# Pooled attention with a mixing layer: the order of loads and splits, the grouping of the values products, and the place of the score scale

## What was changed

- SP queue: the queries to come are loaded between the transfers of set 1 of the batch before (`move(i - 1, 1 - p, 1)`) and those of set 0 (`move(i, p, 0)`), keys and then values behind these; before, values, keys and queries all stood behind both sets. `moe_U` is loaded in the first batch rather than ahead of it.
- GpSimd cuts both heads' queries and then both heads' keys; before, keys and queries of A and then of B. `q_sum` has one buffer per head, and `q_scaled` is gone.
- Values products: three pieces of three key tiles for each set. Set 0: behind tile 8 and, in the next batch, tiles 0 and 1. Set 1: behind tiles 3, 5 and 6 (before, four pieces behind 2, 3, 4 and 5). The output's turn moves from tile 6 to tile 7.
- The scale is no longer multiplied into the queries but given to the exponentials (`scale=SCALE`). The bias is then the negated, scaled maximum: the last reduction becomes a `scalar_tensor_tensor` that takes the larger of the two part maxima and multiplies it by `scales`, a 128 x 1 tile of `-SCALE`.

The first batch's splits, which use `q_sum` and need no scale any more, and the declarations of `q_sum` are left out of the diff.

```diff
@@ -130,13 +129,12 @@
...
             ORDER = [*range(LATE_KTS, NKT), *range(LATE_KTS)]
-            PIECES = [(0, 1), (1, 3), (3, 6), (6, 9)]
-            EARLY_DONE = 1
-            W0_AT = {7: 0, 8: 1}
-            W0_AFTER = {0: 2, 1: 3}
-            W1_AT = {2: 0, 3: 1, 4: 2, 5: 3}
-            COPY_AT = {2: 0, 6: 1}
-            TURN_AT = 6
+            PIECES = [(0, 3), (3, 6), (6, 9)]
+            W0_AT = {8: 0}
+            W0_AFTER = {0: 1, 1: 2}
+            W1_AT = {3: 0, 5: 1, 6: 2}
+            COPY_AT = {2: 0, 7: 1}
+            TURN_AT = 7
             MID = NQT - 1
@@ -212,26 +210,35 @@
...
                     load_q(x, 1)
+                for x in range(2):
                     sp.wait_ge(k_cut[x], 1)
                     load_k(x, 1)
-                sp.dma_start(u_ab[:, :, :, :], moe_U).then_inc(u_in, 16)
 
...
                     i = 2 * m + p
+                    ahead = not (isinstance(i, int) and i >= PAIRS - 2)
                     if not first:
                         move(i - 1, 1 - p, 1)
+                    if ahead and not first:
+                        for x in range(2):
+                            sp.wait_ge(q_added[x], i + 2)
+                            load_q(x, i + 2)
                     move(i, p, 0)
+                    if first:
+                        for x in range(2):
+                            sp.wait_ge(q_added[x], i + 2)
+                            load_q(x, i + 2)
+                    if ahead:
+                        for x in range(2):
+                            sp.wait_ge(k_cut[x], i + 2)
+                            load_k(x, i + 2)
                     if not last:
...
                             load_v(x, i + 1, 1 - p)
-                    if not (isinstance(i, int) and i >= PAIRS - 2):
-                        for x in range(2):
-                            sp.wait_ge(k_cut[x], i + 2)
-                            load_k(x, i + 2)
-                            sp.wait_ge(q_added[x], i + 2)
-                            load_q(x, i + 2)
+                    if first:
+                        sp.dma_start(u_ab[:, :, :, :], moe_U).then_inc(u_in, 16)
 
@@ -244,14 +251,14 @@
...
                 nc.gpsimd.memset(ones[:, :], 1.0).then_inc(pool_step, 1)
-                nc.gpsimd.memset(scales[:, :], SCALE).then_inc(pool_step, 1)
+                nc.gpsimd.memset(scales[:, :], -SCALE).then_inc(pool_step, 1)
                 pool.wait_ge(pool_step, 3)
...
                 pool.wait_ge(q_in[1], 16)
-                nc.gpsimd.tensor_tensor(q_scaled[:, :], q_raw[1][:, 0, :], q_raw[1][:, 1, :], ALU.add
+                nc.gpsimd.tensor_tensor(q_sum[1][:, :], q_raw[1][:, 0, :], q_raw[1][:, 1, :], ALU.add
                                         ).then_inc(q_added[1], 1)
@@ -270,16 +277,13 @@
...
                     at = slice(x * HALF, x * HALF + SQ)
-                    nc.gpsimd.tensor_tensor(q_sum[:, :], q_raw[x][:, 0, :], q_raw[x][:, 1, :], ALU.add
+                    nc.gpsimd.tensor_tensor(q_sum[x][:, :], q_raw[x][:, 0, :], q_raw[x][:, 1, :], ALU.add
                                             ).then_inc(q_added[x], 1)
                     pool.wait_ge(q_added[x], j + 1)
-                    nc.gpsimd.tensor_tensor(q_scaled[:, :], q_sum[:, :], scales[:, :].broadcast_to([P, SQ]), ALU.mult
-                                            ).then_inc(q_step, 1)
-                    pool.wait_ge(q_step, 2 * (j - 1) + x + 1)
-                    nc.gpsimd.tensor_tensor(qT[x][p][0][:, at], q_scaled[:, :], ones[:, :].broadcast_to([P, SQ]),
+                    nc.gpsimd.tensor_tensor(qT[x][p][0][:, at], q_sum[x][:, :], ones[:, :].broadcast_to([P, SQ]),
                                             ALU.mult).then_inc(q_hi[x], 1)
                     pool.wait_ge(q_hi[x], j + 1)
-                    nc.gpsimd.tensor_tensor(qT[x][p][1][:, at], q_scaled[:, :], qT[x][p][0][:, at].bitcast(F32),
+                    nc.gpsimd.tensor_tensor(qT[x][p][1][:, at], q_sum[x][:, :], qT[x][p][0][:, at].bitcast(F32),
                                             ALU.subtract).then_inc(q_cut[x], 1)
@@ -291,10 +295,14 @@
...
                         pool.wait_ge(scores_full, 3 * tiles(i, 0))
+                    pool.wait_ge(k_cut[1], i + 1)
                     for x in range(2):
+                        cut_queries(x, i + 1, 1 - p)
+                    for x in range(2):
+                        pool.wait_ge(q_cut[x], i + 2)
+                        if x:
+                            pool.wait_ge(k_cut[0], i + 2)
                         cut_keys(x, i + 1, 1 - p)
-                        pool.wait_ge(k_cut[x], i + 2)
-                        cut_queries(x, i + 1, 1 - p)
 
@@ -360,7 +368,7 @@
...
                                            skip_group_check=True)
-                    if piece == EARLY_DONE:
+                    if piece == 0:
                         mm.then_inc(early_used, 1)
@@ -416,18 +424,15 @@
...
                 pe.wait_ge(probs_late, NQT * PAIRS)
-                for t in range(0, 3):
-                    mix_low(pe, 0, t)
                 for piece in W0_AFTER.values():
                     values(PAIRS // 2 - 1, 1, 0, piece)
-                for t in range(3, 5):
+                for t in range(0, 2):
                     mix_low(pe, 0, t)
                 pe.wait_ge(out_copied, 2 * PAIRS - 1)
-                for piece in range(EARLY_DONE + 1):
-                    values(PAIRS // 2 - 1, 1, 1, piece)
-                for t in range(5, NQT):
+                values(PAIRS // 2 - 1, 1, 1, 0)
+                for t in range(2, NQT):
                     mix_low(pe, 0, t)
-                for piece in range(EARLY_DONE + 1, len(PIECES)):
+                for piece in range(1, len(PIECES)):
                     values(PAIRS // 2 - 1, 1, 1, piece)
@@ -444,10 +449,10 @@
...
                     nc.scalar.activation(probs[t % 3][:, LATE * C3:S].rearrange("p (c n) -> p c n", c=3 - LATE), ps_early,
-                                         ACT.Exp, bias=neg_max[:, t:t + 1], accum_out=row_sum[:, p, 0, t:t + 1]
+                                         ACT.Exp, bias=neg_max[:, t:t + 1], scale=SCALE, accum_out=row_sum[:, p, 0, t:t + 1]
                                          ).then_inc(probs_early, 1)
                     nc.scalar.activation(probs[t % 3][:, 0:LATE * C3].rearrange("p (c n) -> p c n", c=LATE),
-                                         late_bank(p, t), ACT.Exp, bias=neg_max[:, t:t + 1],
+                                         late_bank(p, t), ACT.Exp, bias=neg_max[:, t:t + 1], scale=SCALE,
                                          accum_out=row_sum[:, p, 1, t:t + 1]).then_inc(probs_late, 1)
@@ -503,8 +507,9 @@
...
                     dve.wait_ge(max_part, 2 * tiles(i, t) + 2)
-                    nc.vector.tensor_reduce(neg_max[:, t:t + 1], part_max[:, t, :], AX_X, ALU.max,
-                                            negate=True).then_inc(max_ready, 1)
+                    nc.vector.scalar_tensor_tensor(out=neg_max[:, t:t + 1], in0=part_max[:, t, 0:1],
+                                                   scalar=part_max[:, t, 1:2], in1=scales[:, :], op0=ALU.max,
+                                                   op1=ALU.mult).then_inc(max_ready, 1)
 
@@ -566,8 +570,6 @@
...
                             normalise(i - 1)
-                        if t == (TURN_AT + 2) % NQT and not first:
-                            normalise_halves(i - 1)
                         if t < MID:
@@ -575,6 +577,8 @@
...
                             invert(i - 1, 1 - p)
+                        if t == TURN_AT + 1 and not first:
+                            normalise_halves(i - 1)
 
```

More of the change, by code:

```diff
@@ L89, in pooled_attention_mixer @@
             q_raw = [sb(f"q_raw{x}", [P, 2, SQ]) for x in "AB"]
-            q_sum, q_scaled = sb("q_sum", [P, SQ]), sb("q_scaled", [P, SQ])
+            q_sum = [sb(f"q_sum{x}", [P, SQ]) for x in "AB"]
             kT = [[sb(f"kT{x}{p}", [P, S], F32R) for p in range(2)] for x in "AB"]
@@ L115, in pooled_attention_mixer @@
             q_added = [sem(f"q_added{x}") for x in "AB"]
-            q_step = sem("q_step")
             q_hi = [sem(f"q_hi{x}") for x in "AB"]
@@ L473, in _ @@
                     act.wait_ge(q_added[x], 1)
-                    nc.scalar.activation(qT[x][0][0][:, at], (q_sum, q_scaled)[x][:, :], ACT.Copy, scale=SCALE
-                                         ).then_inc(q_hi[x], 1)
+                    nc.scalar.activation(qT[x][0][0][:, at], q_sum[x][:, :], ACT.Copy).then_inc(q_hi[x], 1)
                     act.wait_ge(k_in[x], 16)
@@ L548, in _ @@
                 dve.wait_ge(q_in[0], 16)
-                nc.vector.tensor_tensor(q_sum[:, :], q_raw[0][:, 0, :], q_raw[0][:, 1, :], ALU.add
+                nc.vector.tensor_tensor(q_sum[0][:, :], q_raw[0][:, 0, :], q_raw[0][:, 1, :], ALU.add
                                         ).then_inc(q_added[0], 1)
                 dve.wait_ge(q_hi[0], 1)
```

(11 more changed lines are left out.)

## The program it belongs to

```python
def _attn_ref(q, k, v):
    B, H, S, D = q.shape                                   # 4, 8, 1152, 64
    q_pool = q.reshape(B, H, S // 2, 2, D).mean(axis=3)
    scores = 1.0 / np.sqrt(D) * np.matmul(q_pool, k.transpose(0, 1, 3, 2))
    attn = np.exp(scores - np.max(scores, axis=-1, keepdims=True))
    attn = attn / (np.sum(attn, axis=-1, keepdims=True) + 1e-09)
    return np.matmul(attn, v)

def _moe_ref(x, U, V, w_ch1, w_ch2):                       # x: (4, 576, 512), from the heads
    u = x + (x.transpose(0, 2, 1) @ U @ V).transpose(0, 2, 1)
    return u + np.maximum(u @ w_ch1, 0.0) @ w_ch2
```

## Where the time went without the edit

| | |
|---|---|
| median of three runs | 939.42 us (934.62 to 941.01) |
| profiled execution, its time / its span | 940.48 us / 938.7 us |
| granted TensorE clock, mean | 0.988 |
| TensorE, VectorE, ScalarE, GpSimd busy | 875.1, 486.9, 385.6, 344.0 us |
| values products, the 128 x 256 matmuls (L354) | 576 on each of A and B, 397 ns |
| row maximum over two chunks (L502) / one (L504) / of both (L506) | 0.95 / 0.55 / 0.15 us |
| block transpose on VectorE (L516) | 144, 971 ns |
| DMA in the attention (200 to 300 us) | engines 83% busy, 216 GB/s |

### One profiled run, no edit

One profiled execution on the slowest core, in us unless ns is written; L12 is line 12 of the kernel. 1 busy time (PEld: TensorE's weight loads), 2 busy tenths in 40 slices (PEclk: granted clock), 3 DMA queues, 4 the chain that ended last, 5 costly groups with the idle time before them and its releaser, 6 DMA issues. The chain is left out here.

```text
span 938.7 us, 15391 instructions
## 1 busy us (share of the span) xinstructions
PE 875.1 (93%) x5408; PEld 715.8 (76%) x5408; DVE 486.9 (52%) x831; ACT 385.6 (41%) x911; POOL 344.0 (37%) x209
## 2 busy tenths in 40 slices
PE   4969989999989799898998999999999999999998
PEld 3646767767767577676764789998989998989997
DVE  5948868789878888778852521321221321321111
ACT  4746756666657666666641441111111111111110
POOL 5578466866568665786204651000000000000000
PEclk9989999999999999999999999999999999999999
DMA  6687877899786988889556600000000000000101
GB/s 251 167 206 216 232 220 198 210 243 244 214 223 180 243 230 222 207 202 240 141 134 198 222 1 1 35 1 1 35 1 1 34 0 0 34 0 5 30 1 34
DMA packets 129666, 118.60 MB, mean 126 GB/s; under 512 B 10336, under 2 KB 112736, under 8 KB 129632
## 3 DMA queue, kind: packets, MB, share of 16 engines
q1 hardware_dynamic: 129632, 118.14, 46.5%
HBM read 56.75 MB, written 4.72 MB: 65 GB/s over the span
## 5 line engine op out<-in xcount | busy, mean ns | idle before, releaser
L831 DVE SCALAR_TENSOR_TENSOR hT<-trio,hT 128x384 fp32r<-128x384 f32 x96 | 53.5, 557 | 274.4 <-ACT hT L775 274.4
L354 PE MATMUL solo<-pT,v_keysA 128*64 128x256 f32 x576 | 164.2, 397 | 28.7 <-DMA pT<-stage 27.4
L688 PE MATMUL trio<-w_hi,hT 128*128 128x512 f32 x576 | 179.1, 392 | 0.0
L775 ACT ACTIVATE hT<-trio 128x384 fp32r<-128x384 f32 x96 | 47.3, 492 | 306.2 <-PE trio L677 306.2
L502 DVE TENSOR_REDUCE part_max<-trio 128x1 f32<-128x768 f32 x144 | 136.2, 946 | 69.8 <-PE trio L323 68.8
L354 PE MATMUL solo<-pT,v_keysB 128*64 128x256 f32 x576 | 164.2, 397 | 0.0
L516 DVE STREAM_TRANSPOSE stage<-probs 128x768 f32<-128x768 f32 x144 | 139.9, 971 | 17.4 <-DMA pT<-stage 15.5
L677 PE MATMUL trio<-uT_hi,w_hi 128*128 128x384 f32 x384 | 131.0, 341 | 0.0
L677 PE MATMUL trio<-uT_lo,w_hi 128*128 128x384 f32 x384 | 129.4, 337 | 0.0
L677 PE MATMUL trio<-uT_hi,w_lo 128*128 128x384 f32 x384 | 128.8, 335 | 0.0
L449 ACT ACTIVATE probs<-trio,neg_max 128x768 f32<-128x768 f32 x144 | 128.8, 894 | 0.0
(11 more groups left out here) (83 smaller groups left out, 1476.5 us busy)
## 6 DMA issues: line engine op xcount, KB each, us to landing
pT<-stage SPq DMA_DIRECT2D x256, 120.0 KB, 3.8
pT<-stage SPq DMA_DIRECT2D x256, 96.0 KB, 2.2
q_rawA<-in_q_dram SPq DMA_DIRECT2D x16, 576.0 KB, 7.8
k_rawA<-in_k_dram SPq DMA_DIRECT2D x16, 576.0 KB, 6.8
q_rawB<-in_q_dram SPq DMA_DIRECT2D x16, 576.0 KB, 11.5
k_rawB<-in_k_dram SPq DMA_DIRECT2D x16, 576.0 KB, 9.2
w_raw<-in_moe_w_ch_dram SPq DMA_DIRECT2D x16, 512.0 KB, 9.6
v_keysA<-in_v_dram SPq DMA_DIRECT2D x16, 288.0 KB, 3.0
```

The lines of the kernel that those rows point to most:

```text
L354: mm = pe.matmul(ps_out[x * D:(x + 1) * D, 0:2 * P].rearrange("p (a n) -> p a n", a=4), v_keys[x][p][:, kt, :], pT[w][:, kt, :, s:s + 2, : ...
L688: mm = pe.matmul(ps_acc[:, n, :], hT[:, a, f % 2, n * P:(n + 1) * P], w2[b][:, f, :], start=(f == 0 and e == 0), stop=(f == NF - 1 and e = ...
L775: nc.scalar.activation(hT[:, 0, f % 2, :], ps_h[:, f % 2, 0:C3], ACT.Relu).then_inc(h_hi, 1)
L831: nc.vector.scalar_tensor_tensor(out=hT[:, 1, f % 2, :], in0=ps_h[:, f % 2, 0:C3], scalar=0.0, in1=hT[:, 0, f % 2, :].bitcast(F32), op0=AL ...
```

## Forecast, written ahead of the run

The prediction took TensorE in the attention to set the pace (92.75 of 100 us busy), VectorE close behind (81.73). Its terms summed as 939.4 - 20 + 32 = 951 us, with a range of 918 to 972.

## Timing with the edit

New time over old: 1.0725, so slower.

The changed kernel takes 1007.56 us (median of four runs, 1005.86 to 1011.47) against 940.21 us on the same chip: 1.0725 times the time before, 95% interval 1.0657 to 1.0792. The profiled execution has a span of 1004.1 us. What stands behind the last row maximum, mainly the mix and the network, is as long as it was (457.1 us, before 455.9); the attention grew.

What follows compares the result with a forecast made beforehand.

Steps and rivals of the forecast that it cites:

- the new order of loads and splits and the scale in the exponentials: GpSimd in the attention: the two dropped scale multiplications, 1.15 us each, lie off the path and bring nothing.
- 20 us off for the three pieces: TensorE in the attention: about 20 us of its 27.4 us of waits for moved blocks go.
- 32 us on for the maximum: VectorE's last row-maximum step, waiting for GpSimd, adds 2 us a batch, 32 us over 16 batches.
- The mechanism: VectorE in the attention: an operation with two SBUF operands stands still until GpSimd's operation ends, about 0.6 us a maximum.
- a row-sum operation of 0.59 us: VectorE's similar 9-element operation, 200.23 to 200.82, ended 0.03 us after GpSimd's; read as waiting for it.
- some 85 us of waits on the maxima: VectorE, on the way to the exponentials: about 0.6 us a maximum, some 85 us over 144 query tiles.
- tiles 2 and 4: Query tiles left without values products: they hold TensorE about 2.4 us and expose about 1 us each.

## Afterwards

### Why the direction was right and the size was wrong

The main cause: operations of VectorE that read two tensors from SBUF stood still until GpSimd's running operation was over, in front of the exponentials. The change made the last step of the row maximum, done for each of 144 query tiles, such an operation. With that step alone written with one tensor, and everything else of the change in place, the kernel took 970.9 us in place of 1007.6: 36.7 us of a loss of 67. A second such operation, the sum of partial row sums once a batch, stands in the kernel before too, and the new order on GpSimd made it wait longer. With this one written with one tensor as well the kernel took 928.6 us. So the two waits together cost the changed kernel 79 us, a part of which the kernel before pays too. They show on TensorE, whose waits for the exponentials grew from 14.1 to 99.2 us while those for moved blocks fell only from 27.4 to 4.5.

**Which steps failed.** The prediction added three terms: nothing for the new order of loads and splits and the scale in the exponentials, 20 us off for the three pieces, 32 us on for the maximum. The runs add them one at a time. With the order and the scale alone (old four pieces, one-tensor maximum) the kernel took 954.2 us against 942.2 before; with the three pieces as well, 970.9; with the second tensor in the maximum, 1007.6.

Measured: 942.2 + 12.0 (order and scale) + 16.7 (pieces) + 36.7 (maximum) = 1007.6 us. Predicted: 939.4 + 0 - 20 + 32 = 951.4. (The kernel before took 940.2 us beside the changed kernel and 942.2 us beside the two others.)

The term that failed most is the gain from the pieces, which was a loss; next is the order, put at nothing. The split between these two is rough, since the runs with the order and the scale alone took 947.2 to 959.5 us. By the other pairs of runs the pieces cost 10.6 and 12.1 us, and the maximum 42.8 us with the old pieces.

**The mechanism was right.** The prediction took a row-sum operation of 0.59 us, which ended with one of GpSimd's, as VectorE standing still. In the changed kernel the last step of the maximum, one element per partition, took 219 ns at least and up to 1937 ns, and all 74 steps above 0.23 us ended 14 to 23 ns after an operation of GpSimd; with one tensor and a scalar per partition it took 211 to 217 ns in all 144 cases. The Trainium skill's page "SBUF — State Buffer" (Who interferes with whom) says that a two-input VectorE instruction contends with a GpSimd instruction that reads SBUF and one with a single input does not, outside the two-port modes; the runs agree on both halves.

**The price of the maximum was near, but by luck.** The prediction put some 85 us of waits on the maxima and let 32 us of them reach the end, nearly all in tiles 2 and 4, which have no values products. The step took 95.4 us in all, 64.5 us above the one-tensor form (30.9 us), and 36.7 us of the kernel's time went with them. But by the timeline (means of batches 3 to 14) the step took 1.25, 1.93, 0.49 and 1.07 us for tiles 0 to 3, 0.83 us for tile 8 and 0.22 us for tiles 4 to 7: GpSimd's work, 17.9 us without a break, now begins near the end of each batch. TensorE stood idle 2.9 us a batch behind tile 2 and 1.1 us behind tile 4 with the two-tensor maximum and as long with the one-tensor maximum; what went with the second tensor was 2.5 us a batch behind tiles 7, 8 and 0. Put alone into the kernel before, the same step cost only 19.7 us. There GpSimd's work, 20.5 us without a break, began when the keys had come, and the waits fell on tiles 0 to 6, 0.37 to 1.03 us each, and took the place of 22 us of waits for moved blocks.

**The gain of 20 us was a loss.** The prediction took 20 us off for the shorter wait for moved blocks in the regrouped values products. That wait did go, to 4.5 us. But without any wait for GpSimd the new pieces took 928.6 us and the old ones 916.5: the regrouping cut TensorE's waits for moved blocks from 13.0 to 6.1 us and raised those for the exponentials from 9.1 to 40.7. In tiles with no products TensorE has too little to do while VectorE and ScalarE work; by the timeline of that kernel it stood idle 1.09 us in each batch behind tile 2 and as long behind tile 4, where the maxima (3 to 4 and 5 to 6) followed each other 2.44 us apart. The prediction had named those tiles, and charged them only to the longer step.

**A term was missing.** The prediction used the row-sum operation as evidence, put the new order at nothing and did not ask what the new order does to it. Its mean went from 0.84 us to 1.79 us (order and scale with old pieces and a one-tensor maximum), since it now falls on GpSimd's 2.65 us subtraction on A's keys. Writing it with one tensor took 27.5 us of VectorE's time away (29.6 to 2.1 us, new pieces) and 42.3 us of the kernel's. Some of this is TensorE's clock: between 20 and 500 us it was granted 0.94 of full speed on the mean with these waits and 0.99 without, and TensorE's busy time for the same 5408 matmuls fell by 22.0 us (882.8 to 860.8). The rest is idle time of TensorE, above all its waits for the exponentials (64.4 to 40.7 us).

**What stays open.** With old pieces and both operations at one tensor, the new order and the scale in the exponentials took 916.5 us against 942.3 us before, so without the waits for GpSimd they are no loss. Part of these 25.8 us is the wait of the row sum that the kernel before has as well (13.5 us of VectorE); it was not taken out of the kernel before alone, so whether the order and the scale gain anything by themselves is not shown.

### What to carry to other kernels

Before replacing a VectorE operation beside a busy GpSimd, count the tensors that it reads from SBUF: here 128 x 1 elements cost up to 1.94 us with two of them, and 0.21 us with one tensor, a scalar per partition and an immediate. Look for such waits in the spread of a line's durations (least, median, most), since no list of waits showed them here, and when GpSimd's order changes, look again at every such operation that was there already. A saved wait is a gain only if the work that was moved was not covering another chain.

### What was unexpected of the hardware

Taking 27.5 us of waits away from VectorE shortened the kernel by 42.3 us: the granted clock of TensorE rose from 0.94 to 0.99 between 20 and 500 us, and its busy time for the same matmuls fell by 22.0 us. The clock did not simply follow how busy TensorE was: in the changed kernel it was busy 382 of these 480 us at 0.97, and with the one-tensor maximum 413 us at 0.94. What decides between the 1.2 and 2.4 GHz of its two levels within a batch was not tried.
